# Attention in pairs of tiles with twelve-row hash marks, in a fused attention and two-layer FFN kernel

**Profile.** One profiled execution on the slowest core, in us unless ns is written; L12 is line 12 of the kernel. 1 busy time (PEld: TensorE's weight loads), 2 busy tenths in 40 slices (PEclk: granted clock), 3 DMA queues, 4 the chain that ended last, 5 costly groups with the idle time before them and its releaser, 6 DMA issues. The chain is left out here.

```text
span 631.0 us, 10527 instructions
## 1 busy us (share of the span) xinstructions
PE 622.6 (99%) x3396; PEld 539.8 (86%) x3396; DVE 453.8 (72%) x855; ACT 397.5 (63%) x733; POOL 190.9 (30%) x171
## 2 busy tenths in 40 slices
PE   8999999999999999999999999999999999999997
PEld 5899999999999988888888888888888878888886
DVE  4898989999889967976566555576666657475652
ACT  5898898888889966764454444565555345454452
POOL 6248668676867620000000000000000023232330
PEclk9999999999999999999999999999999999999999
DMA  7686999878687422330000000011110022323231
GB/s 216 184 211 174 225 238 215 207 201 209 176 228 180 96 60 64 110 103 18 0 1 0 1 1 2 18 50 51 51 49 19 1 67 68 84 68 84 66 83 51
DMA packets 51957, 61.97 MB, mean 98 GB/s; under 512 B 30032, under 2 KB 36432, under 8 KB 51920
## 3 DMA queue, kind: packets, MB, share of 16 engines
q1 hardware_dynamic: 28400, 55.58, 33.6%
q10 hardware_dynamic: 23520, 5.93, 4.1%
HBM read 25.40 MB, written 3.19 MB: 45 GB/s over the span
## 5 line engine op out<-in xcount | busy, mean ns | idle before, releaser
L780 DVE TENSOR_SCALAR_CACHE_REDUCE junk<-scores 128x768 bf16<-128x768 f32 x96 | 91.4, 953 | 18.5 <-PE scores L889 18.3
L786 DVE TENSOR_TENSOR pt_lo<-probs_t,pt_hi 128x512 fp32r<-128x512 f32 x144 | 95.9, 685 | 6.1 <-ACT pt_hi L687 4.5
L1031 ACT ACTIVATE u_sb<-h 128x512 f32<-128x512 f32 x48 | 28.7, 598 | 112.4 <-PE h L362 112.4
L1184 POOL TENSOR_TENSOR st<-st 128x1 f32<-128x1 f32 x12 | 10.7, 893 | 289.5 <-DVE st L1284 289.5
L671 ACT ACTIVATE probs<-scores,nmax 128x768 f32<-128x768 f32 x96 | 86.4, 900 | 8.0 <-DVE junk L780 7.2
L687 ACT ACTIVATE pt_hi<-probs_t 128x512 fp32r<-128x512 f32 x144 | 81.9, 598 | 13.8 <-PE probs_t L903 10.3
L903 PE MATMUL probs_t<-id_sb,probs 128*128 128x128 f32 x576 | 81.0, 274 | 0.7 <-DVE pt_lo L786 0.7
L927 PE MATMUL pv_out<-pt_hi,v_hl 128*128 128x256 f32 x288 | 79.0, 304 | 0.0
L903 PEld LDWEIGHTS probs_t<-id_sb,probs 128*128 128x128 f32 x576 | 67.8, 140 | 7.7 <-issue 1.2
L927 PE MATMUL pv_out<-pt_lo,v_hl 128*128 128x256 f32 x288 | 72.5, 281 | 0.0
L1109 DVE TENSOR_SCALAR u_sb<-u_sb 128x512 f32<-128x512 f32 x48 | 20.5, 427 | 66.1 <-ACT u_sb L1031 65.9
(11 more groups left out here) (134 smaller groups left out, 1502.2 us busy)
## 6 DMA issues: line engine op xcount, KB each, us to landing
w_raw<-in_w SPq DMA_DIRECT2D x16, 512.0 KB, 4.2
qk_raw<-in_qk_t SPq DMA_DIRECT2D x15, 384.0 KB, 5.7
q_hh<-qk_hi SPq DMA_DIRECT2D x30, 192.0 KB, 4.6
w_raw<-in_w SPq DMA_DIRECT2D x16, 256.0 KB, 2.6
v_raw<-in_v SPq DMA_DIRECT2D x16, 192.0 KB, 3.9
q_lm<-qk_lo SPq DMA_DIRECT2D x16, 192.0 KB, 4.9
k_hl<-qk_lo SPq DMA_DIRECT2D x16, 192.0 KB, 5.4
moved<-pv_sb SPq DMA_DIRECT2D x16, 192.0 KB, 3.7
```

The costliest lines, as they stand in the source:

```text
L780: nc.vector.tensor_scalar(junk[:, j % 2], ps[j % 2][:, :, 0:HALF], -SCALE, None, ALU.mult, ALU.min, accum_out=nmax[:, j % 2:j % 2 + 1]).th ...
L786: nc.vector.tensor_tensor(blocks(pt_lo, jj, g), bankful(jj, g), blocks(pt_hi, jj, g), ALU.subtract).then_inc(s_pl[b], 1)
```

**Timings so far.**

- median of 3 runs: 632.85 us (632.81 to 633.2)
- the profiled execution: 632.77 us, its span 631.0 us
- busy in the span: PE 622.6, DVE 453.8, ACT 397.5, POOL 190.9 us
- busy from 110 to 150 us (attention): PE 40.00, DVE 36.66, ACT 35.45, POOL 28.26 us
- TensorE waits from 20 to 235 us: 1.3 us in 2 places
- first scores product; first transposes: 9.71 us; 13.59 us
- granted TensorE clock: 1.0

**Reference program.**

```python
q_bits = (einsum('bhsd,dk->bhsk', q, proj) > 0)      # 6 bits, same for k
mask = q_bucket[:, :, :, None] == k_bucket[:, :, None, :]
scores = where(mask, scale * q @ k.T, -1e9)
attn = exp(scores - max); attn = attn / (sum(attn) + 1e-9)
x = attn @ v                       # (2, 8, 768, 64), laid out as (1536, 512)
h = x @ w_in;  g = h * tanh(softplus(h));  x = g @ w_out             # 512 -> 2048 -> 512
h = x @ w_in2; solu = h * softmax(h); ln = norm(solu) * g_ln; out = ln @ w_out2  # 512 -> 1024 -> 512
```

**Modification.**

- The table of codes and the code sums go. The bit sums now give each bit twice (24 rows for q, 24 for k, over both halves of the sequence), and one operation on VectorE turns the bits into twelve rows of marks, which DMAs place behind the 64 rows of q_lm and k_hm. The marks are of size 2^80 and add to the negated score where a bit differs.
- q is multiplied by minus the scale ahead of its split, by GpSimd (by ScalarE and VectorE for head 0). The row operation takes a minimum and also writes the scores, capped at 2^79, to a float32 tile in SBUF, held. The exponential reads held, so that the scores' PSUM bank is free once VectorE has read it.
- Probabilities are transposed twelve blocks at a time (a pair of tiles) into three PSUM banks, each with a fixed role, where there were two in turn; the bank of the hash is gone, and bit sums use the first of the three.
- TensorE's order is now, for each pair: scores of two tiles, twelve transposes, the first half of the product with the values, the bit sums (in the second pair of a head), the second half. The queues of ScalarE and VectorE are reordered to match.
- Head 0's parts are put in place by engines and not by DMAs.

```diff
+BIG, FLOOR = float(2.0 ** 80), float(2.0 ** 79)
+MARKS = 2 * NBITS
+BITROWS = 32 + 2 * MARKS
...
+            held = sb(att, "held", [P, 2, SEQ], F32)
...
-                    if jj == 2 * QT:
-                        t, jj = t + 1, 0
+                    if jj >= 2 * QT:
+                        t, jj = t + 1, jj - 2 * QT
                     n, i = 2 * QT * t + jj, 2 * t + jj // QT
                     if not exists(n, NQ):
                         return
...
                     if jj % 2 == 0:
                         upto(s_te, act, QT * t + jj // 2)
                     else:
-                        upto(s_tr[bank_of(jj - 2, 2)], act, fills(t, jj - 2, 2) + 1)
+                        upto(s_tr[2], act, QT * t + jj // 2)
                     if jj % QT == 0:
                         upto(s_den, act, i - 1)
                     nc.scalar.activation(probs[:, jj % 2].rearrange("p (a n) -> p a n", a=2),
-                                         ps[jj % 2][:, :, 0:HALF], ACT.Exp, bias=nmax[:, jj % 2:jj % 2 + 1],
-                                         scale=SCALE, accum_out=rowsum[:, jj // QT, jj % QT, 0:1]).then_inc(s_exp, 1)
+                                         held[:, jj % 2].rearrange("p (a n) -> p a n", a=2), ACT.Exp,
+                                         bias=nmax[:, jj % 2:jj % 2 + 1], scale=-1.0,
+                                         accum_out=rowsum[:, jj // QT, jj % QT, 0:1]).then_inc(s_exp, 1)
...
-                        for j in range(QT):
-                            i, jj = 2 * t + h, QT * h + j
-                            if j % 2 == 0:
-                                g = 2 * GROUPS * t + GROUPS * h + j // 2 - 2
-                                gi, gh = (i, h) if j == 4 else (i - 1, 1 - h)
-                                pv_out(g, gi, gh, (j // 2 - 2) % GROUPS)
-                            exp(t, jj + 1)
-                            if j == 4:
+                        for p in range(GROUPS):
+                            i, jj = 2 * t + h, QT * h + 2 * p
+                            first = isinstance(i, int) and i == 0
+                            upto(s_pv, act, pair_of(t, jj) - 1)
+                            probs_hi(t, jj, 0)
+                            exp(t, jj + 2)
+                            probs_hi(t, jj, 1)
+                            if p == 0 and first:
+                                lower_sums(i + 1)
+                            if p == 1:
                                 lower_sums(i + 2)
-                            if j % 2 == 0:
-                                upto(s_pv, act, 2 * GROUPS * t + GROUPS * h + j // 2 - 1)
-                                probs_hi(t, jj, 0)
-                                if j == 0 and isinstance(i, int) and i == 0:
-                                    lower_sums(i + 1)
-                            else:
-                                probs_hi(t, jj, 1)
-                                probs_hi(t, jj, 2)
+                            exp(t, jj + 3)
+                            probs_hi(t, jj, 2)
+                            pv_out(pair_of(t, jj) - 1, i if p else i - 1, h if p else 1 - h, (p - 1) % GROUPS)
...
                 def bit(i):
 
                     if not exists(i, NHEAD):
                         return
                     dve.wait_ge(s_neg, i + 1)
-                    if isinstance(i, int) and i == 0:
-                        dve.wait_ge(c_one, 1)
-                    nc.vector.tensor_tensor(bits[0:BITROWS], pm[0:BITROWS, 0:HALF], minus_lo[:],
+                    if isinstance(i, int) and i == 1:
+                        dve.wait_ge(s_mk0, 4)
+                    upto(s_mk, dve, i - 1)
+                    nc.vector.tensor_tensor(bits[0:BITROWS], bit_bank(1, 0)[0:BITROWS], minus_lo[:],
                                             ALU.is_gt).then_inc(s_bit, 1)
 
-                def mark(i, half):
+                def mark(i):
                     if not exists(i, NHEAD):
                         return
-                    dve.wait_ge(s_code, 2 * i + half + 1)
-                    if half == 0:
-                        upto(s_md, dve, MARKED * (i - 1))
-                    nc.vector.tensor_scalar(marks[:, HALF * half:HALF * half + HALF], pm[:, 0:HALF],
-                                            -EPS, None, ALU.max).then_inc(s_mk, 1)
+                    dve.wait_ge(s_bit, i + 1)
+                    upto(s_md, dve, MARKED * (i - 1))
+                    nc.vector.tensor_scalar(marks[0:BITROWS], bits[0:BITROWS], factor[2][0:BITROWS],
+                                            factor[3][0:BITROWS], ALU.mult, ALU.add).then_inc(s_mk, 1)
 
                 def row_max(n, j):
 
                     if not exists(n, NQ):
                         return
                     dve.wait_ge(s_sc, n + 1)
-                    upto(s_max, dve, n - 1)
-                    nc.vector.tensor_scalar(junk[:, j % 2], ps[j % 2][:, :, 0:HALF], -SCALE, None, ALU.mult,
-                                            ALU.min, accum_out=nmax[:, j % 2:j % 2 + 1]).then_inc(s_max, 1)
+                    upto(s_exp, dve, n - 1)
+                    nc.vector.tensor_scalar(held[:, j % 2].rearrange("p (a n) -> p a n", a=2), ps[j % 2][:, :, 0:HALF],
+                                            FLOOR, None, ALU.min, ALU.min,
+                                            accum_out=nmax[:, j % 2:j % 2 + 1]).then_inc(s_max, 1)
 
                 def probs_lo(t, jj, g):
-                    b = bank_of(jj, g)
-                    dve.wait_ge(s_ph[b], fills(t, jj, g) + 1)
-                    nc.vector.tensor_tensor(blocks(pt_lo, jj, g), bankful(jj, g), blocks(pt_hi, jj, g),
-                                            ALU.subtract).then_inc(s_pl[b], 1)
+                    dve.wait_ge(s_ph[g], pair_of(t, jj) + 1)
+                    nc.vector.tensor_tensor(blocks(pt_lo, jj, g), bankful(g), blocks(pt_hi, jj, g),
+                                            ALU.subtract).then_inc(s_pl[g], 1)
...
+                row_max(2, 0)
 
                 def body(t):
                     for h in range(2):
-                        for j in range(QT):
-                            i, n = 2 * t + h, 2 * QT * t + QT * h + j
-                            jj = QT * h + j
+                        for p in range(GROUPS):
+                            i, jj = 2 * t + h, QT * h + 2 * p
+                            n = 2 * QT * t + jj
                             first = isinstance(i, int) and i == 0
-                            row_max(n + 2, jj)
-                            if j == 4:
+                            probs_lo(t, jj, 0)
+                            row_max(n + 3, jj + 3)
+                            if p == 2:
+                                row_sums(i, h)
+                            probs_lo(t, jj, 1)
+                            if p == 1:
                                 bit(i + 2)
-                            if j % 2 == 0:
-                                probs_lo(t, jj, 0)
-                            else:
-                                probs_lo(t, jj, 1)
-                                if j == 5:
-                                    row_sums(i, h)
-                                probs_lo(t, jj, 2)
-                            if j == 0 and first:
+                            if p == 0 and first:
                                 bit(i + 1)
-                            if j == 0 and not first:
-                                mark(i + 1, 1)
-                            if j in (1, 2) and first:
-                                mark(i + 1, j - 1)
-                            if j == 5:
+                            row_max(n + 4, jj + 4)
+                            if p == 2:
+                                mark(i + 2)
                                 invert_sums(i, h)
-                                mark(i + 2, 0)
+                            if p == 0 and first:
+                                mark(i + 1)
+                            probs_lo(t, jj, 2)
                 attention_loop(dve, body)
...
-                def code_sums(i, half):
-                    if not exists(i, NHEAD):
-                        return
-                    pe.wait_ge(s_bit, i + 1)
-                    if isinstance(i, int) and i == 0:
-                        pe.wait_ge(c_code, 1)
-                    elif half == 1:
-                        pe.wait_ge(s_mk, 2 * i + 1)
-                    nc.tensor.matmul(code_bank(i, half), codes_sb[:, half, :], bits[:],
-                                     start=True, stop=True).then_inc(s_code, 1)
+                    elif first:
+                        last.then_inc(s_bits0, 1)
 
                 def scores(n, i, s, head, j):
                     if not exists(n, NQ):
                         return
                     if j % QT == 0:
                         if isinstance(i, int) and i == 0:
-                            pe.wait_ge(s_first, 2)
-                            pe.wait_ge(s_first_a, 2)
```

(151 more changed lines are left out.)

121 lines of the change are left out of this document (60 added, 61 removed).

**Estimate beforehand.** The prediction took TensorE to bound attention, with VectorE and ScalarE close behind. Code sums (5.3 us) and longer transpose runs (3.8) gave 9.1 us gross, less 4.5 of waits: net 4.6 us, so 628.2 us, range 622.5 to 633.5.

**Outcome.** New time over old: 1.0315, so slower.

The changed kernel took 652.8 us (652.43 to 653.27, 4 runs) beside 632.83 us of the kernel before on the same chip: 1.0315 times as long, 95% interval 1.0303 to 1.0328, or 20 us slower. The profiled execution has a span of 650.8 us beside 631.0.

The account below looks back on a forecast made before the run.

Parts of the forecast that it names:

- TensorE bounds attention, so what leaves its queue leaves the time: Attention, 110 to 150 us: TensorE always busy, so removed work saves its time unless VectorE or ScalarE make it wait.
- The code sums give 0.175 us each, and one run of twelve transposes in place of two of six saves one 0.08 us change to the products a pair: TensorE in attention: 30 code sums save 5.3 us, 48 changes from transposes to products save 3.8; gross 9.1 us.
- The first instruction of TensorE that needs the late pt_lo is the product with the values, and it comes just in time: Each pair in attention: pt_lo done after some 2.0 us, TensorE reaches the product needing it after 2.0 us.
- The mark and the reciprocal in front of the last pt_lo cost 0.3 us a head: A head's last pair: TensorE waits some 0.3 us behind mark and reciprocal, 15 times, 4.5 us given back.
- The start trades copies for copies and counts as nothing: Start of the kernel: copies replaced by other copies, counted as no change in time.
- The mark costs 0.2 to 0.5 us: VectorE, a head's last pair: mark taken as 0.2 to 0.5 us, as a comparison of as many columns took 0.54.
- The strongest way to the other side: Attention: VectorE and ScalarE pass delays on, minimum and exponential cost a tenth more, TensorE waits 0.3 us in 48 pairs; 638 us.
- the slower side: Whole kernel: the outcome that the change makes it slower, given a chance of 0.13 (faster 0.76, same 0.11).

**Why the prediction was wrong.**

The forecast was 628.2 us (622.5 to 633.5), 4.6 us faster; the kernel takes 652.8 us, 20 us slower. Step by step:

- **TensorE bounds attention, so what leaves its queue leaves the time.** It bounded the kernel before: from 20 to 235 us it waited 1.3 us. Of the changed kernel it no longer holds: from 110 to 150 us alone it was idle for 1.85 us, and the weight loads of its transposes waited 24.1 us from 20 to 235 us, where it was 1.2.
- **The code sums give 0.175 us each, and one run of twelve transposes in place of two of six saves one 0.08 us change to the products a pair.** This held, some 0.6 us a head. The six products with the values that follow other work take 0.71 to 0.72 us where those behind transposes take 0.80, and the code sums' slots are gone. With the run of twelve broken up, at the price of that 0.08 us, and the mark moved behind the last subtraction, the transposes hardly waited (0.3 us in all) and the shortest heads took 13.27 us beside 13.75 before.
- **The first instruction of TensorE that needs the late pt_lo is the product with the values, and it comes just in time.** This is the step that failed, and it is the main cause. The late pt_lo is VectorE's last subtraction of a pair of tiles, which the change put behind a row minimum. It was timed well: it is done 2.0 us after the start of the last scores product that this minimum needs. But what waits for it first is not the product; it is the ninth transpose of the next pair, which overwrites the PSUM bank that the subtraction reads. From that scores product TensorE is there after 0.17 + 0.70 + 0.76 = 1.63 us, some 0.4 us ahead. The run of twelve took about 1.54 us or more in nearly every pair, where 1.14 was counted on, and 1.98 behind the mark, which stands in one pair of three. The three runs of a head took 5.1 to 5.2 us where the six short runs of before took 3.7 (not 3 x 1.14 = 3.4, as some of them were held up by up to 0.2 us already). That is some 1.4 us a head, where 0.3 was forecast. With the 0.6 us saved it gives the 0.8 us by which most heads grew. The weight loads of the transposes waited 24.1 us for pt_lo, in 43 places. The run that shows it: with the four transposes of the third bank issued four products later, products which do not read the late pt_lo and so no longer wait for it, and nothing else changed, the kernel took 639.3 us, 13.5 us less, and the loop over the heads fell from 238.5 to 224.0 us, just under the 224.3 of before.
- **The mark and the reciprocal in front of the last pt_lo cost 0.3 us a head.** Here the mechanism was right and its size too small: 0.44 us a head where the mark ran freely, and more where it did not. With both moved behind the last pt_lo the kernel took 647.8 us, 5.0 us less. With the transposes moved as well it took 640.8 us, no better than with the transposes alone. The later transposes had left 7.5 of the 24.1 us of the wait; the second edit took nearly all of that, but then head 1's marks (waited for 2.35 us, with the granted clock at 0.50 from 31 to 33 us behind it) and GpSimd's parts (0.2 us in every second head) came too late.
- **The start trades copies for copies and counts as nothing.** It cost 4.2 us at the first transposes. Head 0's four mark operations stand one behind the other on VectorE, from 9.12 to 12.32 us; before, two engines made them in 1.0 us. Three of the four took 0.86 to 0.91 us beside GpSimd's operations, one its plain 0.47. So the first scores product came 2.8 us later. Behind the 3.0 us without a product the granted clock was 0.70 from 12.4 to 14 us and 0.50 (1.2 GHz) from 14 to 16 us, where the kernel before had 1.0; that is most of the other 1.4 us, as with the same start and the clock at 1.0 from 12 us on the first transposes came 1.6 us sooner. With two of the marks on ScalarE and warming products through the gap, the first transposes came 2.0 us sooner; the time fell by 2.1 us, the span of the profiled execution by only 0.7, and there the loop over the heads took 2.3 us more, as later marks were held up longer (11.79 us for the fifteen in place of 9.45).
- **The mark costs 0.2 to 0.5 us.** It cost 0.47 us in eleven heads and 0.73 to 1.61 us in four, beside GpSimd. The forecast took a VectorE operation from PSUM as its measure; the mark now reads SBUF. See below for what that exposes it to.
- **The strongest way to the other side**, that a wait of 0.3 us comes in each of 48 pairs, was named, with 638 us. It had the right place, the pair, but not the reason, the ninth transpose; its size was too small (0.4 us, and 0.84 behind the mark), it had nothing for the start, and the slower side was given too little chance. Its own reason was that the minimum and the exponential would take a tenth more; the minimum took 951 ns where it had taken 953, the exponential 933 where it had taken 900.

The rival reading, that VectorE and ScalarE with their fixed work a pair set the period whatever the order, fails against the 13.5 us that TensorE's order alone gave back: the same work of both engines passed in the old time. But they leave little room. With the last pt_lo moved ahead of the row minimum on VectorE, the obvious repair, the kernel took 663.0 us, 10.2 us more: VectorE waited 39.4 us for the third pt_hi and ScalarE 41.2 us for the minimum.

What remains: with the later transposes the kernel is still 6.2 us slower than before. The start holds 3.9 us of it in its profile. The rest lies mostly at the end of the second layer: TensorE waited there 1.2 to 2.0 us for yt_hi in the profiles of the changed kernel and of the two with later transposes, and 0.25 before, in lines that the change does not touch. In the kernel with two of head 0's marks on ScalarE it was 0.2 us. Why is not settled. A second bank in turn for the third bank's four blocks, which should take the wait away, was not tried; the scores hold four banks, the transposes three and the products one.

**What to carry to other kernels.**

When a result comes later than it did, list everything that its completion releases, and that includes whoever overwrites its source. In a rotation of buffers the writer that wants the buffer back often comes before the reader that wants the result; here it was 0.4 us earlier, in nearly every one of 48 pairs. Joining two short runs into one long run saves a fixed cost a run, but it also brings the last buffer's writer forward by the work that used to stand between them; price both, and if the writer comes before the buffer is free, break the run there. And count a serial chain in the first microseconds in full, with the clock that TensorE has behind the idle time.

**What the runs showed of the hardware.**

**A VectorE operation from SBUF waited for GpSimd's.** The mark (56 x 384, float32, one tensor input and the output both in SBUF) takes 0.47 us. The one of the changed kernel that ran into a two-input operation of GpSimd:

```profile
92.31 2.22 POOL L599 TENSOR_TENSOR x_f<-x_f,inv_all 128x768 f32<-128x768 f32 x1
...
93.14 1.61 DVE L777 TENSOR_SCALAR marks<-bits,factors_sb 56x384 fp32r<-56x384 f32 x1
```

It ends at 94.75 us, 0.2 us after GpSimd's operation. Without GpSimd's multiplication twelve of fifteen marks ended so. The marks of the kernel before, which read PSUM, took 515 to 549 ns, all thirty, and the row minimum and pt_lo, each with a PSUM input, took 946 to 953 and 678 to 685 ns on average in every run, the kernel before included. The Trainium skill, "SBUF — State Buffer", section "SBUF: two separate sides", says that VectorE in a mode that uses two ports and GpSimd share a pair of ports as an exclusive lock for the whole instruction; by that rule, these traces agree for GpSimd's two-input operations, and for its casts, as eight marks over the runs ended 0.2 us after one. They differ for its multiplication by a column of factors (2.2 us): over the runs a mark that started in its first 0.6 us ended 1.1 us into it, one that started 0.63 to 1.26 us into it took its plain 0.47, and one that started 1.3 to 1.84 us into it was held to 0.2 us past its end. That is as if it let go once in the middle. The Trainium skill, "VectorE: DVE Perf Modes", section "Mode 2×_2P — use both read ports for one tensor", names a float32 tensor_scalar from SBUF to SBUF as one that uses both ports, and says that the mode needs SBUF; that fits the mark, and PSUM-fed operations going free.

**Less work was slower.** Taking 15 operations of 2.2 us from an engine off the path made the kernel 11.3 us slower. The operations left behind moved onto the mark, which they hold up: it ran into a two-input operation twelve times in fifteen, and the fifteen took 16.66 us in place of 9.45.
